# Expert routing: each partition counts its own expert, with a transposed maximum on VectorE in place of a broadcast matmul

**Profiler page.** The page is one execution under the profiler, slowest core; times in us unless marked ns, Lnnn a source line. Parts: engine busy times, 40 slices in busy tenths (PEclk is TensorE's granted clock), DMA queues, the critical chain, the costliest instruction groups (busy, mean ns, idle before and its releaser), DMA issues. The chain is left out here.

```text
span 887.0 us, 16658 instructions
## 1 busy us (share of the span) xinstructions
PE 806.8 (91%) x6075; PEld 720.6 (81%) x6075; DVE 589.0 (66%) x1487; ACT 455.2 (51%) x1057; POOL 209.3 (24%) x259
## 2 busy tenths in 40 slices
PE   6888789999999999999999996278899999989995
PEld 4666579999999989989999985267788888889995
DVE  5989858867867768777786674757667565663121
ACT  5999956555556456555555551031425243353461
POOL 5563001412422412421241110001021120212211
PEclk9999989999999999999999998569899999999999
DMA  6998424567467465565565530386668595776960
GB/s 232 289 285 307 135 75 143 190 214 236 144 217 231 170 235 189 191 225 179 200 205 173 170 119 35 119 289 217 215 219 311 192 349 197 254 263 230 355 236 27
DMA packets 73866, 183.23 MB, mean 207 GB/s; under 512 B 7056, under 2 KB 26000, under 8 KB 73792
## 3 DMA queue, kind: packets, MB, share of 16 engines
q1 hardware_dynamic: 49648, 96.19, 31.0%
q0 software_dynamic: 24000, 85.73, 28.9%
q10 hardware_dynamic: 144, 0.31, 0.1%
HBM read 134.50 MB, written 47.71 MB: 205 GB/s over the span
## 5 line engine op out<-in xcount | busy, mean ns | idle before, releaser
L790 ACT ACTIVATE d_angle<-d_angle 128x384 f32<-128x384 f32 x96 | 50.4, 525 | 153.5 <-DVE d_angle L718 153.5
L659 PE MATMUL d_x<-k_w_hi,d_gh 128*128 128x512 f32 x288 | 114.4, 397 | 0.6 <-DVE d_gl L728 0.6
L660 PE MATMUL d_x<-k_w_hi,d_gl 128*128 128x512 f32 x288 | 114.4, 397 | 0.0
L661 PE MATMUL d_x<-k_w_lo,d_gh 128*128 128x512 f32 x288 | 113.9, 396 | 0.0
L714 DVE TENSOR_SCALAR d_turns<-d_h 128x384 int32<-128x384 f32 x96 | 53.3, 556 | 68.8 <-PE d_h L642 68.6
L595 POOL DMA_DIRECT2D w_low<-k_raw x64 | 36.4, 569 | 261.9 <-DVE k_raw L758 261.9
L728 DVE TENSOR_TENSOR d_gl<-d_angle,d_gh 128x384 fp32r<-128x384 f32 x96 | 68.6, 714 | 31.7 <-ACT d_gh L799 28.2
L1431 ACT ACTIVATE k_w_hi<-k_raw 128x1024 fp32r<-128x1024 f32 x64 | 67.3, 1052 | 38.7 <-DMA k_raw<-in_w 38.7
L642 PE MATMUL d_h<-k_xh,k_w_hi 128*128 128x384 f32 x384 | 83.3, 339 | 1.7 <-PEq L135 1.7
L642 PE MATMUL d_h<-k_xh,k_w_lo 128*128 128x384 f32 x384 | 83.4, 339 | 0.0
L642 PE MATMUL d_h<-k_xl,k_w_hi 128*128 128x384 f32 x384 | 82.9, 338 | 0.0
(11 more groups left out here) (192 smaller groups left out, 1788.8 us busy)
## 6 DMA issues: line engine op xcount, KB each, us to landing
k_raw<-in_w POOLq DMA_DIRECT2D x64, 512.0 KB, 5.0
w_low<-k_raw POOLq DMA_DIRECT2D x64, 512.0 KB, 3.0
k_raw<-in_w SPq DMA_DIRECT2D x64, 512.0 KB, 5.7
k_w_lo<-w_low SPq DMA_DIRECT2D x64, 512.0 KB, 6.3
a_v<-in_vW SPq DMA_DIRECT2D x16, 384.0 KB, 6.3
a_q<-in_qT SPq DMA_DIRECT2D x16, 288.0 KB, 3.5
x<-k_plain SPq DMA_DIRECT2D x16, 288.0 KB, 6.3
x_rows<-d_xs SPq DMA_DIRECT2D x18, 256.0 KB, 2.1
```

What stands on the lines that cost most here:

```text
L659: nc.tensor.matmul(ps_x[m][:], gh[f % GR][:, g], wh[1][:, w], start=f == 0, stop=False)
L660: nc.tensor.matmul(ps_x[m][:], gl[f % GR][:, g], wh[1][:, w], start=False, stop=False)
L661: last = nc.tensor.matmul(ps_x[m][:], gh[f % GR][:, g], wl[1][:, w], start=False, stop=f == FC - 1)
L790: nc.scalar.activation(angle[i][:], angle[i][:], ACT.Abs).then_inc(s_abs, 1)
```

**Old kernel.**

| what | value |
| --- | --- |
| median of 3 runs | 890.03 us (889.07 to 891.61) |
| span of the profiled execution | 887.0 us |
| TensorE matmul busy, whole span | 806.8 us, 91% |
| VectorE, ScalarE busy | 66%, 51% |
| 546 to 560 us (phase 0): TensorE busy, granted clock | 4.72 of 14 us, 0.50 |
| 610 to 620 us: TensorE busy, granted clock | 6.90 of 10 us, 0.86 |
| 620 to 630 us: TensorE busy, granted clock | 7.29 of 10 us, 0.63 |
| 640 to 740 us: TensorE busy, VectorE busy, granted clock | 97.15 and 64.84 of 100 us, 1.00 |
| 810 to 887 us (after the last phase): TensorE busy | 67.65 of 77 us |
| VectorE product of 128x144 and 128x288 bf16 elements | 289 ns, 459 ns |

**Reference program.**

```python
logits = x @ w_gate                      # 2304 tokens, 8 experts
order = np.argsort(-logits.flatten())
for idx in order:
    tok, e = (int(idx) // E, int(idx) % E)
    if assigned[tok] >= 0 or counts[e] >= cap:
        continue
    assigned[tok] = e
    counts[e] += 1
...
for e in range(E):
    mask = assigned == e
    h = np.maximum(x[mask] @ w1[e], 0.0)
    out[mask] = h @ w2[e]
```

**Patch.**

`cand` is copied 16 times side by side into `crowd`, so that the stationary operand of a count has 128 columns and partition p gets the counts of expert p mod 8. Each partition compares its own count with its own places and sums the flags into its digit; the maximum over 32 partitions, by a transposed reduction on VectorE, stands in for flags and broadcast matmul. Keys are scaled so that a digit is a plain number, and the extra round for the ends is gone: the next expert and the places used are read from the last round's counts. The last round has 33 steps instead of 31. The quotas are set anew, 8 in a phase instead of 16, with the same sum of 106; the first row transposes move a little. Some buffers share memory, and the small tables change.

```diff
 LOW_BITS = 11
 HIGH_OFFSET = 1 << 20
-STEPS = [(64, 1 << 15), (32, 1 << 10), (32, 1 << 5), (32, 1), (64, 32), (32, 1)]
-HIGH_STEPS = 4
+TOP = 1 << 15
+ROUNDS, HIGH_ROUNDS = 6, 4
+COUNTED = [63, 31, 31, 31, 63, 33]
+QUAD = 32
+HOT = 9
...
-    f32, bf16 = mybir.dt.float32, mybir.dt.bfloat16
-    return (sb("free", [P, NB], f32), sb("takers", [P, 2, NB, E], bf16), sb("places", [E, 1], f32),
-            sb("w8", [P, E], f32), sb("w8col", [E, 1], f32), sb("ident8", [E, E], f32),
-            sb("ones8", [E, P], bf16), sb("ones", [P, P], bf16), sb("after", [P, P], bf16),
-            sb("zeros", [P, 2 * NB], f32),
-            [sb(f"steps{i}", [P, k - 1], f32) for i, (k, _) in enumerate(STEPS)],
+    f32, bf16, i32 = mybir.dt.float32, mybir.dt.bfloat16, mybir.dt.int32
+    return (sb("free", [P, NB], f32), sb("takers", [P, 2, NB, E], bf16), sb("places", [P, 1], f32),
+            sb("w8", [P, E], f32), sb("w8col", [P, 1], f32), sb("laneno", [P, 1], i32),
+            sb("ones", [P, P], bf16), sb("after", [P, P], bf16), sb("zeros", [P, 2 * NB], f32),
+            sb("steps63", [P, 63], f32), sb("steps63_64", [P, 63], f32), sb("steps31_32", [P, 31], f32),
+            sb("steps33_32", [P, 33], f32), sb("upto", [P, 33], f32),
             sb("blockno", [P, NB], f32), sb("lane", [P, 1], f32), sb("edges", [P, SBN + 1], f32),
             sb("slots", [P, SB], f32), sb("open", [P, E], f32))
...
     table(w8, [[-1, E]], E)
-    table(w8col, [[0, 1]], E, -1)
+    table(laneno, [[0, 1]], 0, 1)
     put(pool.memset(free[:], 1.0))
     put(pool.memset(takers[:], 0.0))
     put(pool.memset(open_[:], 1.0))
     put(pool.memset(places[:], float(CAP)))
-    put(pool.memset(ident8[:], 0.0))
-    put(pool.memset(ones8[:], 1.0))
     put(pool.memset(ones[:], 1.0))
     put(pool.memset(after[:], 1.0))
     put(pool.memset(zeros[:], 0.0))
-    for t, (k, step) in zip(steps_t, STEPS):
-        table(t, [[-step, k - 1]], step * (k - 1))
+    table(steps63, [[1, 63]], 1)
+    table(steps63_64, [[1, 63]], 1)
+    table(steps31_32, [[1, 31]], 1)
+    table(steps33_32, [[1, 33]], 0)
+    table(upto, [[1, 33]], 0)
...
     table(slots, [[1, SB]], 1)
     pool.wait_ge(s_tab, n)
-    put(pool.affine_select(out=ident8[:], in_=ident8[:], compare_op=ALU.not_equal, fill=1.0, base=0,
-                           pattern=[[-1, E]], channel_multiplier=1))
+    for t, part in ((steps63_64, 64), (steps31_32, 32), (steps33_32, 32)):
+        put(pool.tensor_scalar(t[:], t[:], 1.0 / part, None, ALU.mult))
...
+            w8col, laneno = tables[4:6]
+            dve.wait_ge(s_tab, N_TABLES)
+            nc.vector.tensor_scalar(laneno[:], laneno[:], E - 1, None, ALU.bitwise_and).then_inc(s_lane, 1)
+            dve.wait_ge(s_lane, 1)
+            nc.vector.tensor_scalar(w8col[:], laneno[:], -1.0, float(E), ALU.mult, ALU.add).then_inc(s_lane, 1)
...
+        crowd = sb("crowd", [P, NB, P], bf16)
...
                         yield "back", j - 1, f
                 for f in range(F2C):
-                    if j < LAST and f >= F2C - AHEAD:
-                        yield "rows", j + 1, f - (F2C - AHEAD)
+                    for c, at in enumerate(ROWS_AT[min(j, 1)] if j < LAST else ()):
+                        if at == f:
+                            yield "rows", j + 1, c
                     yield "project", j, f
...
-                    if c % (NB // 2) == 0:
-                        pe.wait_ge(s_who, 2 * k + 1 + c // (NB // 2))
+                    if c % HOT == 0:
+                        pe.wait_ge(s_who, NB // HOT * k + 1 + c // HOT)
                     last = nc.tensor.matmul(ps_x[0:SB, IDS], rowhot[:, c, :],
                                             who[:, c, :, :].rearrange("p a j -> p (a j)"),
                                             start=c == 0, stop=c == NB - 1)
@@ -1146,19 +1160,19 @@
 
             def ranks(k):
                 pe.wait_ge(s_mem, k + 1)
-                nc.tensor.matmul(ps_r[:, 0:2 * NB], after[:], member[:], start=True, stop=True)
-                nc.tensor.matmul(ps_r[:, 64:64 + 2 * NB], ones[:], member[:], start=True, stop=True)\
+                nc.tensor.matmul(ps_r[:, BEFORE], after[:], member[:], start=True, stop=True)
+                nc.tensor.matmul(ps_r[:, TOTALS], ones[:], member[:], start=True, stop=True)\
                     .then_inc(s_rank, 1)
 
...
                 slot = 0
-                for r, (kk, _s) in enumerate(STEPS):
+                for r, n in enumerate(COUNTED):
                     advance(reach(k, slot))
                     slot += 1
-                    pe.wait_ge(s_above, (ROUNDS + 1) * k + r + 1)
+                    pe.wait_ge(s_above, ROUNDS * k + r + 1)
                     for c in range(NB):
-                        last = nc.tensor.matmul(ps_r[0:E, 0:kk - 1], cand[:, c, :], above[:, c, 0:kk - 1],
+                        last = nc.tensor.matmul(ps_r[:, 0:n], crowd[:, c, :], above[:, c, 0:n],
                                                 start=c == 0, stop=c == NB - 1)
                     last.then_inc(s_cnt, 1)
                     if r == 0:
@@ -1166,22 +1180,6 @@
                         slot += 1
                         if k > 1:
                             place_ids(k - 1)
-                    advance(reach(k, slot))
-                    slot += 1
-                    pe.wait_ge(s_flags, (ROUNDS + 1) * k + r + 1)
-                    nc.tensor.matmul(ps_r[:, 0:kk - 1], ones8[:], flags[:, 0:kk - 1], start=True, stop=True)\
-                        .then_inc(s_bc, 1)
-                advance(reach(k, slot))
-                slot += 1
-                pe.wait_ge(s_above, (ROUNDS + 1) * (k + 1))
-                for c in range(NB):
-                    last = nc.tensor.matmul(ps_r[0:E, 0:2], cand[:, c, :], ends[:, c, :],
-                                            start=c == 0, stop=c == NB - 1)
-                last.then_inc(s_cnt, 1)
-                advance(reach(k, slot))
-                slot += 1
-                pe.wait_ge(s_flags, (ROUNDS + 1) * (k + 1))
-                nc.tensor.matmul(ps_r[:, SPREAD], ones8[:], diag[:], start=True, stop=True).then_inc(s_bc, 1)
                 advance(reach(k, slot))
                 slot += 1
                 ranks(k)
...
                 step(V.tensor_tensor(choice[:], mark[:], over(markmax[:], E), ALU.is_equal),
-                     V.tensor_scalar(keys2[0][:], highi[:], float(HIGH_OFFSET), None, ALU.add))
+                     V.tensor_scalar(keys2[0][:], highi[:], float(HIGH_OFFSET), 1.0 / TOP, ALU.add, ALU.mult),
+                     V.tensor_scalar(lowf[:], low[:], 1.0 / (1 << LOW_BITS), None, ALU.mult))
...
+            def most(out, each):
+
+                return V.tensor_reduce(out[:], each[:].to_broadcast([P, QUAD]), AX.X, ALU.max, apply_transpose=True)
+
             def phase(k):
                 slot = 0
                 key, spare = keys2
-                V.tensor_tensor(cand, choice[:], over(free[:], E), ALU.mult)
-                for r, (kk, width) in enumerate(STEPS):
-                    if r == 0 or r == HIGH_STEPS:
-                        V.tensor_tensor(above[:, :, 0:kk - 1], over(key[:], kk - 1), across(steps_t[r][:], kk - 1),
-                                        ALU.is_ge).then_inc(s_above, 1)
+                step(V.tensor_tensor(cand, choice[:], over(free[:], E), ALU.mult))
+                V.tensor_copy(crowd[:].rearrange("p c (r e) -> p c r e", e=E),
+                              cand.unsqueeze(2).to_broadcast([P, NB, P // E, E]))
+                for r, n in enumerate(COUNTED):
+                    if r == 0 or r == HIGH_ROUNDS:
+                        V.tensor_tensor(above[:, :, 0:n], over(key[:], n), across(steps_t[r][:], n), ALU.is_ge)\
+                            .then_inc(s_above, 1)
+                        if r:
+                            step(V.tensor_scalar(spare[:], key[:], 64.0, None, ALU.mult))
+                            key, spare = spare, key
                     else:
-                        V.scalar_tensor_tensor(above[:, :, 0:kk - 1], over(key[:], kk - 1), delta[:],
-                                               across(steps_t[r][:], kk - 1), ALU.subtract, ALU.is_ge)\
-                            .then_inc(s_above, 1)
-                        step(V.tensor_scalar(spare[:], key[:], delta[:], None, ALU.subtract))
+                        V.scalar_tensor_tensor(above[:, :, 0:n], over(key[:], n), digit[:], across(steps_t[r][:], n),
+                                               ALU.subtract, ALU.is_ge).then_inc(s_above, 1)
+                        step(V.tensor_scalar(spare[:], key[:], digit[:], float(QUAD), ALU.subtract, ALU.mult))
                         key, spare = spare, key
                     low_parts(reach(k, slot))
                     slot += 1
@@ -1308,50 +1315,38 @@
                             owners()
                         low_parts(reach(k, slot))
                         slot += 1
-                    dve.wait_ge(s_cnt, (ROUNDS + 1) * k + r + 1)
```

(129 more changed lines are left out.)

**Forecast.** Phase 0 was taken as bound by its chain of waits, from the third phase on by TensorE's own time. +1 - 4.5 - 3 = -6.5 us from 890.03 gave 883.5 us, range 877 to 891.

**After the run.** The edit hardly moved the run time (-0.44%).

| kernel | median of its runs | against before |
| --- | --- | --- |
| before | 891.61 us (13 runs, 888.37 to 896.45) | |
| after | 887.34 us (13 runs, 885.17 to 891.03) | 0.9956, interval 0.9937 to 0.9974 |

The kernel became about 4 us faster, 0.44%. The forecast was 883.5 us, 6.5 us under the 890.03 us that it started from. The sign was right and the size was not. The traced execution of the kernel after has a span of 887.2 us, that of before 887.0 us. So the two spans hide the gain, and the first thing to find is where each stage begins.

The account below looks back on a forecast made before the run.

Parts of the forecast that it names:

- Phase 0: First phase of giving tokens to experts, where the chain of waits runs through every search operation at half clock: about +1 us.
- each round's answer: Phase 0, flags, broadcast matmul and capped sum: 0.74 us becomes about 0.55, so 0.2 less in each of six rounds.
- The count with 128 stationary columns: Phase 0, 18 pairs with 128 columns instead of 8: wide loads taken as quick, +0.35 us a round at half clock.
- The crowd copy: Phase 0, writing 2304 bf16 elements a partition: between 0.7 and 2.7 us, put at 1.2.
- The strongest rival: Counts: wide loads cost like 96-column ones, in proportion; +3 us a phase, +9 in phase 0, about 908 us; slower 0.14.
- Phases 2 to 6: Search and expert matmuls share TensorE, only its own time counts: net -0.9 us a phase, -4.5 in all.
- A broadcast: Phases 2 to 6, seven removed per phase, each some 0.13 us of gap between expert matmuls on TensorE.
- The stretch before 630 us: From 610 to 630 us, TensorE idles 5.8 us at clock 0.63; fewer waits and more expert work ahead: -3 us.

**Why the prediction was right in its sign and wrong in its size.**

The main cause of the outcome: the new search, with its quotas, makes the stage shorter by more than was forecast, and two waits of TensorE that grew with it (from 2.5 to 11.0 us, and from 0.9 to 2.9 us) give most of that back. With both taken away, by moving two VectorE calls and nothing else, the routing and expert stage takes 325.4 us; in the kernel after it takes 337.9, in the kernel before 342.7. So 17.3 us lie between the kernel before and the mended one, and the two late calls cost 12.5 of them. A small part of the 17.3 is not the search's: the kernel before had such waits too, 3.4 us in all, and the two moves weren't tried on it. The 4.8 us between 342.7 and 337.9 agree with the 4.3 us between the medians, 891.61 and 887.34 us. By place they are: 1.9 us won in phase 0, 7.7 us won in the rest up to the end of the second expert, 5.0 us lost from there to the end of the sixth, 0.2 us won behind it. The forecast for the same was 1 us lost, 3 us won before 630 us, and 4.5 us won in phases 2 to 6.

**Phase 0 was forecast 1 us longer and came out 1.9 us shorter.** From the start of the keys to the write of its members (`e_member`) it went from 23.4 to 21.6 us. The forecast 0.2 us saved in each round's answer was right (0.74 to 0.51 us). Two terms were mis-sized. The count with 128 stationary columns was put at 0.35 us more a round at half clock and cost 0.02 more, 0.68 against 0.66 us. The crowd copy, which makes the 128 columns, was put at 1.2 us and took 0.76.

**The strongest rival, that wide loads cost in proportion to their columns, did not come true.** (Its 908 us does not follow from its terms as they stand: 890 us, 9 for phase 0 and five times 3 are 914. With the 1.45 us taken off that each phase saves, they are 907.) It rested on the 125 ns of a 96-column load. The 128-column load takes 96 ns, and 18 pairs take 0.46 us at full clock where 8 columns took 0.54. The Trainium skill, page "TensorE: Matmul & The Clock Gate", section "Weight-path perf modes — Fast Weight Load (FWL) and DoubleRow", states that the fast load is switched on when the number of weights is 128 and the type is not FP32. The trace agrees: of bf16 loads, those of 128 columns are quicker than those of 96.

**Phases 2 to 6 were forecast 0.9 us shorter each, 4.5 us in all, by TensorE's time alone. This is the step that failed.** Instead the stretch from the end of the second expert to the end of the sixth became 5.0 us longer. The prediction held that only TensorE's time counts where TensorE is 97% busy, and put new waits there at nothing. It did not follow the operations of VectorE that TensorE needs at the end of a phase. TensorE's own saving was larger than forecast: with the late split mended, an expert takes 35.2 us where the kernel before took 38.0. Of these 2.8 us, 2.1 come back when the broadcasts and the ends round are put back as matmuls that nobody reads. A broadcast was taken for 0.13 us, a gap on one side of it; with both gaps it is 0.32 us, and it was so in the kernel before: around one of its broadcasts, expert matmuls start at 736.66 and 737.24 us, 0.58 apart with one between them, instead of 0.26. Yet in the kernel after, the third and fourth experts take 38.5 and 38.3 us, more than before.

**What it missed is how little work TensorE has left behind the last count.** TensorE can start the next expert only when VectorE has split the last chunk of its rows, and this split stands behind the end of the routing phase in VectorE's program, before the change and after it. From the end of the last count to the split VectorE needs 4.3 us in both kernels (669.93 to 674.23, and 667.41 to 671.69). What changed is the work beside it. By the old quotas 13 pieces of expert work, with the last broadcast among them, lay between that count and the matmul that needs the split, and they lasted 4.3 us; by the new quotas there are 8, and they last 2.2 us. So TensorE stands still for 2.57 us at four expert ends, where it stood for about 0.5. Behind three of the four the granted clock falls: at the first, the next 12 matmuls take 2.85 us instead of 1.58. With the split alone moved to the middle of that tail the kernel took 878.2 us, 9 us less than the kernel after, and the stage was 8.6 us shorter. That the split came late is shown by this; that quotas which leave 13 pieces there would have done as well is likely and wasn't tried. The Trainium skill, the same page, section "Architectural detail: the array is 16× 32×32, not 1× 128×128", calls ScalarE and VectorE strictly first in, first out. The trace agrees: the split's data were there at 668.45 us, and it ran at 671.69, after everything ahead of it.

**The stretch before 630 us was forecast 3 us shorter and gained more.** The first expert ended 5.95 us earlier after the keys, of which phase 0 is 1.9, and the second 3.6 us earlier on top. With the old quotas for the first phases the first expert's end kept 5.0 of the 5.95 us, and the second all of its 3.6: the gain comes from the shorter search, with the row transposes that the change moved, and not from the new quotas. The 3 us forecast for this stretch were 7.7.

**Between the fifth and the sixth expert 5.5 us were lost, which no term foresaw.** Two waits lie there. One is the fourth of the waits for the late split: with the split moved, the distance falls from 38.5 to 36.0 us. The other comes from the last phase. The old quota of a phase reached piece 535, and the low part of the next expert's first hidden block, which ends at piece 534, was written in it. The new quota reaches 533. The write slipped behind the tables of the seventh expert, and TensorE waited 2.48 us for it. With that write moved ahead of the tables as well, the distance falls from 36.0 to 32.6 us (before: 33.0), and the kernel took 873.94 us.

What stays open: an expert took 38.0 us before and takes 37.3 with the early split and the removed matmuls put back. The runs don't divide these 0.7 us between cheaper counts (0.08 us each, six in a phase) and the wait of 0.5 us for the split, which the kernel before still had. Whether the kernel before would gain from the early split, and whether other quotas would do in its place, wasn't tried. That the keys start at different times was seen to go with the granted clock in attention; what makes the clock drop there wasn't tried.

**What to carry to other kernels.**

When round trips between two engines are removed and the busy engine's work is spread anew, look at each operation that it needs from its helper: how long is the helper's chain ahead of that operation, and how much work does the busy engine have beside it? Here VectorE's chain ahead of the split stayed at 4.3 us, and TensorE's work beside it shrank from 4.3 to 2.2 us. The mend is to leave more work there, or to move the operation up in the helper's program, as was done here. And compare stages from a common event: two spans of 887 us hid a stage that was 4.8 us shorter.

**What the runs showed of the hardware that was not expected.**

- A count of 18 bf16 pairs with 31 moving columns takes 0.46 us with 128 stationary columns and 0.54 us with 8, at full clock: 26 against 30 ns a pair. The count with the wide loads is the quicker one, although a wide load's row shows 96 ns against 85.
- One small bf16 matmul between expert matmuls of 288 columns costs 0.32 us, while expert matmuls start 0.13 us apart.
- A standstill of TensorE of 2.57 us in an otherwise full stretch was followed by a fall of the granted clock from 1.00 to 0.50 in three of four such cases. Behind the first of them 12 matmuls take 2.85 us instead of 1.58. Behind the remaining one, 2.58 us long and ended at 748.98 us, it stayed at 1.00.
- The VectorE copy of 2304 bf16 elements a partition takes 0.76 us, a third of a nanosecond an element, where the product of two bf16 tensors takes 1.2 ns for each further element (289 ns for 144, 459 ns for 288).
- The transposed maximum over 32 partitions takes 0.21 us.
